# The last block's second layer computed transposed, its logits summed by chunks of outputs

## The diff under test

In the last block the four PSUM banks of the second layer now hold 128 outputs by 512 tokens each: the pieces of `w_out` are the stationary operand and the split hidden values the moving one. ScalarE copies each bank to `y_T_last`. The logits of all four token tiles are accumulated chunk by chunk, each chunk of 128 outputs adding its part. Only after the logits does TensorE transpose `y_T_last` back to rows, into banks 1, 2, 3 and 5; ScalarE copies these to `y_sb`, from where the stores to `y_rows` and `out` go as before. The five idle matmuls behind the logits are left out. VectorE's four copies of transposed tiles are gone.

```diff
...
 
+ROW_BANKS = (1, 2, 3, 5)
...
                 act.wait_ge(s_["g_ready"], g + 1)
                 act.activation(gh[:, g % 3, :], gb[:, g % 2, :], ACT.Copy).then_inc(s_["gh_ready"], 1)
 
+            def yT_copies():
+
+                act.wait_ge(s_["gated"], EARLY_T * GATE_ROWS)
+                for c in range(KC):
+                    act.wait_ge(s_["y_step"], (BLOCKS - 1) * (FT + BT - 1) + FT + c)
+                    act.activation(y_T_last[:, :, c, :], banks[:, 2 + c, :].rearrange("p (t n) -> p t n", n=P), ACT.Copy)\
+                        .then_inc(s_["yT_ready"], 1)
+
+            def last_y_copies():
+
+                act.wait_ge(s_["y_stored"], (BLOCKS - 1) * 32)
+                act.wait_ge(s_["y_kept"], (BLOCKS - 1) * 32)
+                for t in range(BT):
+                    act.wait_ge(s_["yT_done"], t + 1)
+                    act.activation(y_sb[:, t, :], banks[:, ROW_BANKS[t], :], ACT.Copy).then_inc(s_["y_ready"], 1)
+
             def y_copies(n):
 
                 if n:
...
                     if n == BLOCKS - 1 and j == 12:
                         exponentials(0)
             g_high(FT * BLOCKS - 1)
-            y_copies(BLOCKS - 1)
+            yT_copies()
+            last_y_copies()
             exponentials(1)
 
             def w2_high(g):
...
                 dve.tensor_tensor(W[:, j, 1:4:2, :], w_raw[j][:, 1:4:2, :], W[:, j, 0:4:2, :].bitcast(F32), ALU.subtract)\
                     .then_inc(s_["w_done"], 1)
 
-            def y_T_copy(i):
-
-                t = i - EARLY_T
-                dve.wait_ge(s_["yT_done"], t + 1)
-                dve.tensor_copy(y_T_last[:, t].rearrange("p c n -> p (c n)"), banks[:, t, :]).then_inc(s_["yT_ready"], 1)
-
             def logits_copy():
-                dve.wait_ge(s_["lg_step"], BT)
+                dve.wait_ge(s_["lg_step"], 1)
                 n9 = BT * GATE_ROWS
                 dve.tensor_copy(lg_flat[:, EARLY_T * GATE_ROWS:], banks[:, 7, 0:n9]).then_inc(s_["lg_read"], 1)
 
...
                     elif last and j == 13:
                         gates(0)
             g_low(FT * BLOCKS - 1)
-            for i in range(EARLY_T, TILES):
-                y_T_copy(i)
             logits_copy()
             choose(1)
             places(1)
...
                                    stop=(j == FT - 1 and i == 2))
                 return mm
 
+            def down_chunk(j, c):
+                at = ((BLOCKS - 1) * FT + j) % 3
+                hi, lo = (W[:, j, part, c * P:c * P + P] for part in (2, 3))
+                for i, (w, g) in enumerate(((hi, gh), (hi, gl), (lo, gh))):
+                    mm = pe.matmul(banks[:, 2 + c, :], w, g[:, at, :], start=(j == 0 and i == 0),
+                                   stop=(j == FT - 1 and i == 2))
+                return mm
+
             def down(n, j):
                 pe.wait_ge(s_["gl_ready"], n * FT + j + 1)
                 if n and j == 0:
                     pe.wait_ge(s_["y_ready"], n * BT)
                 for t in range(BT):
-                    mm = down_tile(n, j, t)
+                    mm = down_tile(n, j, t) if n < BLOCKS - 1 else down_chunk(j, t)
                     if t == BT - 1 or j == FT - 1:
                         mm.then_inc(s_["y_step"], 1)
 
-            def y_transposes(i):
-
-                pe.wait_ge(s_["y_ready"], i + 1)
-                to = banks[:, i - EARLY_T, :]
+            def y_transposes(t):
+
                 for c in range(KC):
-                    mm = pe.transpose(to[:, c * P:c * P + P], y_sb[:, i % BT, c * P:c * P + P], ident[:, :])
+                    mm = pe.transpose(banks[:, ROW_BANKS[t], c * P:c * P + P], y_T_last[:, t, c, :], ident[:, :])
                 mm.then_inc(s_["yT_done"], 1)
 
-            def scores_of(i):
-                t = i - EARLY_T
-                pe.wait_ge(s_["yT_ready"], t + 1)
-                if t == 0:
-                    pe.wait_ge(s_["gated"], EARLY_T * GATE_ROWS)
-                x = y_T_last[:, t]
-                for c in range(KC):
-                    mm = pe.matmul(banks[:, 7, t * (EXPERTS + 1):(t + 1) * (EXPERTS + 1)], x[:, c, :],
-                                   w_ge[:, c, :], start=(c == 0), stop=(c == KC - 1))
-                mm.then_inc(s_["lg_step"], 1)
+            def scores_of(c):
+
+                pe.wait_ge(s_["yT_ready"], c + 1)
+                for t in range(BT):
+                    mm = pe.matmul(banks[:, 7, t * GATE_ROWS:(t + 1) * GATE_ROWS], y_T_last[:, t, c, :], w_ge[:, c, :],
+                                   start=(c == 0 and t == 0), stop=(c == KC - 1), skip_group_check=True)
+                if c == KC - 1:
+                    mm.then_inc(s_["lg_step"], 1)
 
             flat = chosen_b[:, :, :].rearrange("p t e -> p (t e)")
 
...
 
             down(BLOCKS - 1, FT - 2)
 
-            def last_down(t):
+            def last_down(c):
                 pe.wait_ge(s_["gl_ready"], BLOCKS * FT)
-                down_tile(BLOCKS - 1, FT - 1, t).then_inc(s_["y_step"], 1)
+                down_chunk(FT - 1, c).then_inc(s_["y_step"], 1)
 
             last_down(0)
             last_down(1)
             last_down(2)
-            y_transposes(EARLY_T)
+            scores_of(0)
+            scores_of(1)
             last_down(3)
-            y_transposes(EARLY_T + 1)
-            scores_of(EARLY_T)
-            y_transposes(EARLY_T + 2)
-            scores_of(EARLY_T + 1)
-            y_transposes(EARLY_T + 3)
-            scores_of(EARLY_T + 2)
-            scores_of(EARLY_T + 3)
+            scores_of(2)
+            scores_of(3)
+            for t in range(BT):
+                y_transposes(t)
 
             def idle_work(count):
 
                 for _ in range(count):
                     pe.matmul(banks[:, 0, 0:P], ident[:, :], ident[:, :], start=True, stop=True)
 
-            idle_work(5)
             ranks(1)
             for t in range(TILES):
                 mm = pe.matmul(banks[:, 4, 0:EXPERTS], ones_b[:, :], chosen_b[:, t, :], start=(t == 0),
```

## What the kernel has to compute

```python
x = attention(q, k, v, proj)                 # 1536 tokens x 512
h = x @ w_in                                 # 512 -> 2048
g = where(h > 0, h, exp(min(h, 0)) - 1)
x = g @ w_out                                # second layer, 2048 -> 512: called y in the kernel
compute = x @ w_skip > 0
logits = x @ w_gate                          # 8 experts
e = argmax(logits); gate = softmax(logits)[e]
out = x
out[compute] = x + gate * (relu(x @ w1[e]) @ w2[e])
```

## Baseline

| | before |
|---|---|
| median of 3 runs | 613.95 us (612.03 to 616.76) |
| the profiled execution's own time | 612.08 us |
| its span | 610.2 us |
| TensorE (PE) busy | 595.9 us, 98% |
| VectorE (DVE) busy | 347.6 us, 57% |
| ScalarE (ACT) busy | 289.2 us, 47% |
| GpSimd (POOL) busy | 239.7 us, 39% |

### Profiler output for the unedited kernel

One profiled execution on the slowest core, in us unless ns is written; L12 is line 12 of the kernel. 1 busy time (PEld: TensorE's weight loads), 2 busy tenths in 40 slices (PEclk: granted clock), 3 DMA queues, 4 the chain that ended last, 5 costly groups with the idle time before them and its releaser, 6 DMA issues.

```text
span 610.2 us, 8480 instructions
## 1 busy us (share of the span) xinstructions
PE 595.9 (98%) x3206; PEld 465.2 (76%) x3206; DVE 347.6 (57%) x562; ACT 289.2 (47%) x415; POOL 239.7 (39%) x181
## 2 busy tenths in 40 slices
PE   8899999999999999999999999999999989999996
PEld 6666666666656658888888888888888879999995
DVE  6767776777667304654323765548854357565561
ACT  5367676777786546445442333342333313333430
POOL 7465779888898960530100200000000557111121
PEclk9999999999999999999999999999999999999999
DMA  6323446344442043600061000045555159997000
GB/s 177 80 70 84 110 111 168 73 140 112 110 108 49 26 164 106 196 1 1 19 231 44 1 2 0 18 180 178 195 205 197 55 200 391 400 378 290 17 13 27
DMA packets 36904, 75.16 MB, mean 123 GB/s; under 512 B 9244, under 2 KB 11292, under 8 KB 36864
## 3 DMA queue, kind: packets, MB, share of 16 engines
q1 hardware_dynamic: 35424, 70.58, 36.3%
q0 software_dynamic: 1280, 3.65, 1.6%
q10 hardware_dynamic: 160, 0.39, 0.3%
HBM read 59.27 MB, written 8.44 MB: 111 GB/s over the span
## 4 chain that ended last, share of the span: by engine, by line
PE 95%; DVE 2%; DMA 1%; issue 1%; ACT 1%; POOL 0%; SPq 0%; POOLq 0%; ACTq 0%
PE banks L1382 22%; PE banks L1390 21%; PE banks L1339 10%; PE banks L1528 9%; PE banks L1549 7%; PE banks L1326 6%; PE banks L1302 6%; PE banks L1327 5%; PE banks L1350 2%; PE banks L1287 2%; DVE row_max_pad L962 1%; DMA proj_both<-in_proj 1%; PE banks L1308 1%; PE banks L1514 1%; PE banks L1357 1%
## 5 line engine op out<-in xcount | busy, mean ns | idle before, releaser
L1382 PE MATMUL banks<-x_hi,w_split 128*128 128x512 f32 x384 | 126.5, 390 | 0.9 <-ACT probs L761 0.9
L1390 PE MATMUL banks<-w_split,g_hi 128*128 128x512 f32 x384 | 118.6, 391 | 0.0
L604 POOL TENSOR_TENSOR probs_sum<-probs_sum,probs 128x768 f32<-128x768 f32 x64 | 108.0, 1687 | 12.8 <-ACT probs L761 5.9
L1126 DVE SCALAR_TENSOR_TENSOR g<-g,banks 128x512 f32<-128x512 f32 x48 | 33.0, 688 | 133.2 <-ACT g L866 133.2
L962 DVE TENSOR_REDUCE row_max_pad<-banks 128x1 f32<-128x768 f32 x96 | 90.0, 952 | 26.8 <-PE banks L1302 24.9
L863 ACT ACTIVATE g<-banks 128x512 f32<-128x512 f32 x48 | 28.7, 598 | 157.0 <-PE banks L1382 156.9
L761 ACT ACTIVATE probs<-banks 128x768 f32<-128x768 f32 x96 | 77.0, 808 | 50.0 <-PE banks L1327 49.0
L1382 PEld LDWEIGHTS banks<-x_hi,w_split 128*128 128x128 f32 x384 | 72.1, 188 | 17.3 <-ACT probs L761 1.2
L1390 PEld LDWEIGHTS banks<-w_split,g_hi 128*128 128x128 f32 x384 | 71.7, 188 | 14.7
L1390 PE MATMUL banks<-w_split,g_lo 128*128 128x512 f32 x192 | 74.8, 390 | 0.0
L1382 PE MATMUL banks<-x_lo,w_split 128*128 128x512 f32 x192 | 74.8, 389 | 0.0
(11 more groups left out here) (160 smaller groups left out, 873.0 us busy)
## 6 DMA issues: line engine op xcount, KB each, us to landing
expert_w<-in_moe_w SPq DMA_DIRECT2D x32, 1024.0 KB, 8.1
w_raw<-in_w_tiles SPq DMA_DIRECT2D x16, 512.0 KB, 4.8
qk_T<-in_qk_t SPq DMA_DIRECT2D x14, 384.0 KB, 4.4
v_nat<-in_v SPq DMA_DIRECT2D x16, 192.0 KB, 3.1
k_hi_lo_T<-q_hi_rows_T SPq DMA_DIRECT2D x16, 192.0 KB, 2.5
k_hi_lo_T<-q_lo_hi_T SPq DMA_DIRECT2D x16, 192.0 KB, 2.5
rden_rows<-den_rows SPq DMA_DIRECT2D x16, 192.0 KB, 3.5
out<-y SPq DMA_DIRECT2D x6, 512.0 KB, 3.0
```

Of the source, the lines that this page charges most:

```text
L604: pool.tensor_tensor(total, before_it, part, ALU.add).then_inc(s_["sum_step"], 1)
L1126: dve.scalar_tensor_tensor(gb[:, g % 2, :], gb[:, g % 2, :], -1.0, banks[:, g % 2, 0:BN], ALU.add, ALU.max).then_inc(s_["g_ready"], 1)
L1382: mm = pe.matmul(banks[:, g % 2, 0:BN], w, x, start=(c == 0 and i == 0), stop=(c == KC - 1 and i == 2))
L1390: mm = pe.matmul(banks[:, 2 + t, :], g, W[:, j, part, :], start=(j == 0 and i == 0), stop=(j == FT - 1 and i == 2))
```

## Forecast, written ahead of the run

The prediction took one chain to set the end: logits, expert choice, indices, gather, an expert's first transposes. Late y_rows stores replace the indices as the wait, adding 0.3 to 1 us, for 614.7 us, range 612.3 to 618.5.

## On the chip

New time over old: 1.0025, so close to no change.

The changed kernel takes 614.18 us (median of 20 runs, 613.9 to 614.8) against 612.21 us before (20 runs): a ratio of 1.0025, with a 95% interval of 1.0015 to 1.0035. It is slower by 2.0 us, far within 1%.

What follows compares the result with a forecast made beforehand.

Steps and rivals of the forecast that it cites:

- The hand-over of the wait: At the last block's gather: the wait passes from indices to y_rows stores, the gather starting near 495.5 us instead of 495.15.
- the gain on the logits: Last bank: transposes leave the path, so the logits end near 489.4 us instead of 491.1; the gain of 1.3 is lost.
- The sum at full clock: Last block's end, granted clock 1.00 as before: the later gather and the out stores add 0.3 to 1 us.
- ScalarE's copies of the rows: Behind the transposes back to rows: 0.63 us each, 1.88 for three, so four end near 492.5 us.
- The second store: Last store to y_rows: lands 2.7 us after the row copies, near 495.2 us.
- From the store's landing to the gather: GpSimd's start of the gather: near 495.5 us, after the second store lands near 495.2.
- stores to `out` running into the gather: During the gather: stores to out, 4.0 us to landing, now overlap it and add a few tenths of a us.
- the clock in the transposes: Transposes back to rows, behind the logits ending near 489.4 us: no slowdown counted, first transposed tile ready near 490.0.
- the indices' gain: Before the gather: indices ready near 493.3 or 493.6 us, the transposes holding up the rank matmuls only a little.
- The risk named for the clock: TensorE's wait for the gather: clock falls to half, transposes and first experts run at it up to 8 us, about 622.
- a wait of some 3 us: TensorE before the gathered rows: idle matmuls end 1.3 us earlier than 497.4, leaving it idle for some 3 us.

## Afterwards

### Why the prediction was right in kind and short in size

The main cause of the measured outcome, 2.0 us more: the rows of y now come behind the logits, and their stores, not the indices, release the gather. Times inside a profile are counted here from the first matmul behind the third of the last block's four banks, since what lies ahead of it ends up to 1.1 us earlier or later from one profiled execution to the next. Counted so, the gather started at 12.00 us with the change and at 10.03 before. In the same changed kernel the indices alone would have let it start near 9.98 (an estimate: their last operation began at 9.51, and before the change the gather began 0.47 behind that operation). When the last block's stores to the row tensor were fed from a tile that was ready, the indices ended the wait again, and the kernel took 611.89 us against 611.98 before on the same chip. A second cost, the half clock of TensorE, adds to the first and was not forecast where it fell.

**The hand-over of the wait was forecast and is what happened.** The prediction said that the gain on the logits would be lost because the stores would end the wait. The profile names the store as GpSimd's releaser, where it had named the indices. The earlier logits were worth something: with the stores fed from a ready tile and the logits' matmuls widened from 9 to 126 columns, which held the clock, the gather started 1.66 us earlier than before, and the kernel took 609.99 us, a ratio of 0.9959 (0.9943 to 0.9975).

**The sum at full clock came out, partly by luck.** It said 0.3 to 1 us more. With the logits' matmuls widened alone the clock stayed at 1.00 up to the gather, which then started at 10.87 us: 0.84 more than before. But its terms were off both ways. ScalarE's copies of the rows ended 6.95 us behind the first logits matmul where 7.4 were forecast. The second store landed 3.04 us behind them where 2.7 were forecast. From the store's landing to the gather the prediction allowed 0.3 us, but 0.88 passed in each kernel in which the store came last; behind the indices it was 0.28. Some tenths were added for stores to `out` running into the gather; the gather took 3.47 us against 3.48 before, and 3.49 with those stores moved behind it, so that term is zero.

**The term that failed is the clock in the transposes.** The sum took the 16 transposes back to rows at the full rate, with the first group ready 0.6 us behind the logits. In the changed kernel the granted clock was 0.50, or 1.2 GHz, from shortly after 489.0 to about 492.5 us, and the transposes took 3.40 us against 1.91 with wide logits. Gather at 12.00 against 10.87 us: 1.13 us of the 1.97. Two kernels that differ only in the logits' columns, both with the wait for the gather filled by idle matmuls, agree: 11.99 us with 9 columns against 10.90 with 126, and 614.79 against 613.49 us. The low clock also cancelled the indices' gain, which had been forecast near 493.3 to 493.6: the rank matmuls, which count each token's place and stand behind the transposes, began 1.5 us after the experts were chosen, and the indices' last operation started at 494.74, against 494.68 before.

With the stores fed from a ready tile the executions still fell into two groups: five with a mean clock of 0.998 or 0.999 took 609.31 to 610.64 us, seven with a lower one 611.81 to 617.51. In the profiled one, of the second group, the clock was at 0.50 from about 488 to 498 us and the gather started at 10.95 us, still later than before. So the equal medians there do not mean that nothing was lost: by this trace, the only one kept, the clock took back what the stores gave.

**The risk named for the clock lay in the wrong place, but is real.** The prediction feared a fall while TensorE waits for the gather, with a time near 622, some 8 us over its base. It expected a wait of some 3 us because the idle matmuls would end earlier. The wait was 3.35 us in the profiled execution of the changed kernel, but because the gather came later, and the clock stayed at 1.00 over it. With the wide logits, though, it fell just there, in a wait of 3.81 us, and stayed low until after 504 us, at a time of 614.91. That low clock cost about 2.3 us and not 8 (an estimate from that trace and the changed kernel's: from the first matmul on the gathered rows to the first expert 2.80 us against 1.57, from there to the span's end 110.9 against 109.8). So holding the clock at one place alone moved the cost to the other. With wide logits and the wait filled by idle matmuls the clock was 1.00 from the logits to the experts, and the kernel took 613.49 us against 612.35 before, a ratio of 1.0005 (0.9987 to 1.0022). The wait filled alone gave nothing: 614.79 us.

The Trainium skill, page "TensorE: Matmul & The Clock Gate", section "What's actually happening", says that the clock has two levels, set by how busy the engine has lately been. The two levels agree with the rows, 0.50 and 1.00. The rows' busy share does not show what sets them: it was 1.00 from 483 us up to the fall at 489 us.

**The time as such.** 614.18 lies near the forecast of 614.7, partly because the forecast stood on a median of three runs, 613.95, which 20 runs put at 612.21. As a difference, 0.75 us was forecast and 1.97 measured: that the time came so near is luck.

What stays open: why the clock held in some executions with 9-column logits and over a wait of 3.81 us. In one such execution, with the stores to `out` behind the gather, the gather started at 10.78 us; its span of 609.9 also has 1.05 us from an earlier start of the logits. Why GpSimd starts later behind a store than behind the indices is open too; moving the stores to `out` behind the gather did not shorten it (0.88 us). Nor is it known where the clock stood in most executions of the kernel before: the profiled one had a mean clock of 0.999, but on one chip 21 of 23 had 0.989 to 0.996. Their times, 611.51 to 613.90 us, lie about those of the two with 0.999 (611.98 and 612.63), so the loss of 2 us does not hang on this, but its split between stores and clock is read from single profiles.

### What to carry to other kernels

If a result is wanted in two forms, write down for each form when it lands where the paths join; taking work off the path that ends last gains only up to the other's landing. Where narrow matmuls are gathered into one stretch, read the granted clock of them and of what follows, since the busy share looks full (1.00 here at either clock). When a wait grows, price what the idle engine's clock may do behind it, and test the clock at both places together.

### What the hardware showed unexpectedly

The granted clock fell to 0.50 at a PE busy share of 1.00, in the second of two runs of 16 passes of 9 columns with three matmuls of 512 columns between them. It did so in three of four profiled kernels with that stretch, and in none of the three with 126 columns in their place. That is one profile for each kernel; that the columns decide is likely, and not shown for every execution.

GpSimd's gather began 0.88 to 0.89 us after the landing of the store that released it, in five kernels, and about 0.28 us after VectorE's index operation, in three.

With 52 passes of idle matmuls on TensorE instead of 26 the gather's transfer took 4.02 and 4.08 us; in the other kernels whose chain shows it, it took 3.44 to 3.53. No run here tells why.
